# Attention with the values as the stationary operand, row sums from the exponential, and an earlier routing maximum

## The edit

The product of probabilities and values swaps its operands: the values (64 columns) are stationary, the turned probabilities move, and the two heads write to the lower and upper 64 partitions of one result, already turned. The column of ones goes; the row sums come from ScalarE's exponential by its accumulator, VectorE takes reciprocals of them, TensorE spreads those over the partitions with a product against the identity, ScalarE copies the spread rows to SBUF, and VectorE multiplies the result with them, straight into x. The turns and copies of the normalised heads go. The turned probabilities use bank 4 for all groups but 3 and 5. The maximum over all logits is taken after the operands of the second tile and ahead of those of the third, not after both. The rest of the diff, left out here, follows from this: names and counts of semaphores, and the loads of the values without room for the 65th column.

```diff
@@ -126,11 +125,12 @@
-        heads = place("heads", [PART, 2, QT_N, PART], F32)[0]
+        den_rows = place("den_rows", [PART, S], F32)[0]
-        rden = place("rden", [PART, 2, QT_N], F32)[0]
+        sums = place("sums", [PART, 2, 2, QT_N], F32)[0]
+        rden = place("rden", [PART, 2, 2, QT_N], F32)[0]
@@ -164,7 +164,7 @@
         q_lo = share("q_lo", [PART, 2, S], F32R)
         k_hi = share("k_hi", [PART, 2, S], F32R)
         k_lo = share("k_lo", [PART, 2, S], F32R)
-        vv = share("vv", [PART, 2, QT_N, 2, DV], F32)
+        vv = share("vv", [PART, 2, QT_N, 2, D], F32)
         share = region(last_at, y_at + y_size)
         x_last = share("x_last", [PART, KC, PAIR], F32)
         share = region(hh_at, hl_at)
@@ -179,6 +179,7 @@
         bank = [ctx.enter_context(nc.psum_tensor(f"bank{i}", [PART, 512], F32)) for i in range(6)]
         mix_bank = ctx.enter_context(nc.psum_tensor("mix_bank", [PART, 2, 512], F32))
         bank += [mix_bank[:, 0, :], mix_bank[:, 1, :]]
+        mixes = mix_bank[:, :, :].rearrange("p a n -> p (a n)")
 
         scratch = [nc.dram_tensor(f"operands{i}", (PAIR_TILES, PRODUCTS, PART, 4 * TOK), F32, kind="Internal").ap()
                    for i in range(2)]
@@ -235,7 +236,7 @@
 
         def turn_bank(g):
 
-            return bank[4 + (g in (1, 5))]
+            return bank[4 + (g in (3, 5))]
 
         def turn_columns(g):
 
@@ -528,12 +528,13 @@
                 split_pair(m)
                 for n, q in PIECES.get(m, ()):
                     make_operand(n, q)
-            for n in range(1, PAIR_TILES):
-                for q in range(PRODUCTS):
-                    make_operand(n, q)
+            for q in range(PRODUCTS):
+                make_operand(1, q)
 
             pool.wait_ge(sk_pmax, 1)
             nc.gpsimd.partition_all_reduce(sk_max[:, 1:2], sk_max[:, 0:1], PART, REDUCE_MAX).then_inc(sk_gmax, 1)
+            for q in range(PRODUCTS):
+                make_operand(2, q)
 
             with pool.Fori(1, MOE_UNITS) as v:
                 w1_sums(v)
@@ -582,10 +583,11 @@
             def turn_bank_free(n):
 
                 m, g = divmod(n, NG)
-                if g == 5:
-                    pe.wait_ge(*((x_out, 2 * m) if m else copied(1)))
-                elif n >= 2:
-                    pe.wait_ge(*copied(n - 2 if g in (0, 1, 2) else n - 1))
+                if g == 3:
+                    if m:
+                        pe.wait_ge(den_out, m)
+                elif n:
+                    pe.wait_ge(*copied(n - 1 if g in (1, 2) else n - 2))
 
             def turn(n):
 
@@ -602,39 +604,29 @@
 
                 m, g = divmod(n, NG)
                 h, tiles = GROUPS[g]
-                if n == 0:
-                    pe.wait_ge(v_ones, 1)
-                    pe.wait_ge(mix_clear, 1)
                 if g == 0:
                     pe.wait_ge(v_in[m % 2], (m // 2 + 1) * 64)
                 if g == 0 and m:
-                    pe.wait_ge(normed, m)
+                    pe.wait_ge(x_out, m)
                 pe.wait_ge(*copied(n))
                 for j, t in enumerate(tiles):
                     mine = [s for s in pt_slots(g) if s[0] == j]
                     for s, (_, i, rows, col, nq) in enumerate(mine):
-                        last = nc.tensor.matmul(mix_bank[0:nq, h, t * DV:(t + 1) * DV], probsT[0:rows, n % 4, col:col + nq],
-                                                vv[0:rows, m % 2, blocks(t)[i][0], h, :],
+                        last = nc.tensor.matmul(mixes[h * D:(h + 1) * D, QT[t][0]:QT[t][0] + nq],
+                                                vv[0:rows, m % 2, blocks(t)[i][0], h, :], probsT[0:rows, n % 4, col:col + nq],
                                                 start=(s == 0), stop=(s == len(mine) - 1))
                 last.then_inc(mixed, 1)
 
-            def turn_x_tiles(m):
-
-                pe.wait_ge(normed, m + 1)
-                if m < BLOCKS - 1:
-                    pe.wait_ge(*copied(NG * (m + 1) + 1))
-                else:
-                    pe.wait_ge(*copied(ALL - 1))
-                for t in range(QT_N - 1):
-                    last = nc.tensor.transpose(bank[5][:, t * PART:(t + 1) * PART], heads[:, m % 2, t, :], ident[:, :])
-                last.then_inc(x_turned, 1)
-
-            def turn_x_rest(m):
-
-                pe.wait_ge(x_out, 2 * m + 1)
-                rest = S % PART
-                nc.tensor.transpose(bank[5][:, 0:rest], heads[0:rest, m % 2, QT_N - 1, :],
-                                    ident[0:rest, 0:rest]).then_inc(x_turned, 1)
+            def spread_den(m):
+
+                pe.wait_ge(rden_ok, m + 1)
+                pe.wait_ge(*copied(NG * m + NG - 1))
+                for t, (q0, nq, _, _) in enumerate(QT):
+                    to = bank[5][:, q0:q0 + nq] if t < QT_N - 1 else mixes[:, S:S + nq]
+                    for h in range(2):
+                        last = nc.tensor.matmul(to[h * D:(h + 1) * D, :], rden[0:nq, m % 2, h, t:t + 1].to_broadcast([nq, D]),
+                                                ident[0:nq, 0:nq], start=True, stop=True)
+                last.then_inc(den_spread, 1)
 
             def stage(n):
 
@@ -643,14 +635,12 @@
                     score(n // 2 + 2)
                 if n < 0:
                     return
-                if g == 4 and m:
-                    turn_x_rest(m - 1)
                 turn(n)
-                if g == 2 and m:
-                    turn_x_tiles(m - 1)
                 for k in {0: (n - 1,), 3: (n - 3, n - 2, n - 1), 4: (n - 1,), 5: (n - 1,)}.get(g, ()):
                     if k >= 0:
                         mix(k)
+                if g == 0 and m:
+                    spread_den(m - 1)
 
             for n in range(-4, ALL):
                 stage(n)
@@ -760,10 +750,9 @@
             product(0, 0, 0)
             product(0, 0, 1)
             mix(ALL - 1)
+            spread_den(BLOCKS - 1)
             product(0, 0, 2)
-            turn_x_tiles(BLOCKS - 1)
             product(0, 0, 3)
-            turn_x_rest(BLOCKS - 1)
             product(0, 0, 4)
             gate_logits()
             for n in range(5, PER_TILE):
@@ -810,12 +799,16 @@
         @block.scalar
         def _(act):
             def expo(n):
-                g = n % NG
+                m, g = divmod(n, NG)
+                h = GROUPS[g][0]
+                if m >= 2 and g == 0:
+                    act.wait_ge(den_ok, m - 1)
                 act.wait_ge(biased, n + 1)
                 for j, t in enumerate(GROUPS[g][1]):
                     _, nq, _, kw = QT[t]
                     last = nc.scalar.activation(probs[0:nq, n % 4, j, 0:kw], probs[0:nq, n % 4, j, 0:kw], ACT.Exp,
-                                                bias=neg_max[0:nq, n % 4, j:j + 1], scale=-1.0)
+                                                bias=neg_max[0:nq, n % 4, j:j + 1], scale=-1.0,
+                                                accum_out=sums[0:nq, m % 2, h, t:t + 1])
                 last.then_inc(exped, 1)
 
             def turn_out(n):
@@ -826,33 +819,25 @@
                 width = turn_columns(g)
                 nc.scalar.activation(probsT[:, n % 4, 0:width], turn_bank(g)[:, 0:width], ACT.Copy).then_inc(turn_act, 1)
 
-            def x_copy(m, o, w):
-
-                b, p = divmod(m, PAIRS)
-                act.wait_ge(x_turned, 2 * m + 1 + (o > 0))
-                start, end = b * S + o, b * S + o + w
-                while start < end:
-                    t = start // PAIR
-                    stop = min(end, (t + 1) * PAIR)
-                    at = start - (b * S + o)
-                    last = nc.scalar.activation(xT[t][:, p, start - t * PAIR:stop - t * PAIR],
-                                                bank[5][:, at:at + stop - start], ACT.Copy)
-                    start = stop
-                last.then_inc(x_out, 1)
+            def den_copy(m):
+                act.wait_ge(den_spread, m + 1)
+                if m:
+                    act.wait_ge(x_out, m)
+                nc.scalar.activation(den_rows[:, 0:512], bank[5][:, 0:512], ACT.Copy)
+                nc.scalar.activation(den_rows[:, 512:S], mixes[:, S:S + S - 512], ACT.Copy).then_inc(den_out, 1)
 
             def stage(n):
                 m, g = divmod(n, NG)
                 if n >= 1 and (n - 1) % NG not in BY_DVE:
                     turn_out(n - 1)
-                if g == 3 and m >= 1:
-                    x_copy(m - 1, 0, 512)
-                if g == 5 and m >= 1:
-                    x_copy(m - 1, 512, S - 512)
+                if g == 1 and m >= 1:
+                    den_copy(m - 1)
                 if n + 2 < ALL:
                     expo(n + 2)
 
 
             act.wait_ge(consts, CONSTS)
+            act.wait_ge(sums_clear, 1)
             nc.scalar.activation(sk_max[:, 3:4], ident[:, 0:1], ACT.Exp)
             for n in range(-2, ALL):
                 stage(n)
@@ -913,11 +898,10 @@
                     for n in range(SUB):
```

(73 more changed lines are left out.)

## The computation

```python
# attention: q, k, v are (B=4, H=8, S=576, D=64); window 128
scores = scale * np.matmul(q, k.transpose(0, 1, 3, 2))
mask = (rel >= 0) & (rel < window)
scores = np.where(mask, scores + bias[None], -1000000000.0)
scores = scores - np.max(scores, axis=-1, keepdims=True)
attn = np.exp(scores)
attn = attn / (np.sum(attn, axis=-1, keepdims=True) + 1e-09)
x = np.matmul(attn, v).transpose(0, 2, 1, 3).reshape(2304, 512)
# routed experts, E=8, F=1024
logits = x @ w_gate
P = np.exp(logits - logits.max())
for _ in range(8):
    P /= P.sum(1, keepdims=True) + 1e-09
    P /= P.sum(0, keepdims=True) + 1e-09
    P *= N / E
for e in range(E):
    out += P[:, e:e + 1] * (np.maximum(x @ w1[e], 0.0) @ w2[e])
# second layer, d_ff=2048
h = out @ w_in
result = (h * np.cos(h)) @ w_out
```

## The kernel as it stood

| What | Value |
|---|---|
| Time, median of three | 2064.16 us |
| The profiled execution: its own time, its span | 2077.02 us, 2075.2 us |
| TensorE busy (matmul) | 2045.3 us, 99% of the span |
| VectorE, ScalarE, GpSimd busy | 982.6, 686.8, 741.9 us |
| TensorE busy from 100 to 140 us, inside attention | 38.58 of 40 us |
| ScalarE, VectorE busy in the same 40 us | 24.81, 22.43 us |
| Exponential of 128 x 256 on ScalarE (line 817) | 501 ns, 96 of them |
| Copy of turned x, 128 x 512 on ScalarE (line 838), at 181.29 us | 0.60 us |
| TensorE busy from 246.4 to 253.95 us | 0.04 of 7.55 us |

### One profiled run, no edit

One profiled execution on the slowest core, in us unless ns is written; L12 is line 12 of the kernel. 1 busy time (PEld: TensorE's weight loads), 2 busy tenths in 40 slices (PEclk: granted clock), 3 DMA queues, 4 the chain that ended last, 5 costly groups with the idle time before them and its releaser, 6 DMA issues.

```text
span 2075.2 us, 32822 instructions
## 1 busy us (share of the span) xinstructions
PE 2045.3 (99%) x10950; PEld 1840.3 (89%) x10950; DVE 982.6 (47%) x2032; ACT 686.8 (33%) x1537; POOL 741.9 (36%) x705
## 2 busy tenths in 40 slices
PE   8999899999999999999999999999999999999999
PEld 7888788899899899899899899899899898998998
DVE  4554254454343443443443443344344347756666
ACT  4654122222222222222222122122122244655655
POOL 8584541322223031422223032322313498424210
PEclk9999999999999999999999999999999999999999
DMA  3457663644553554554554463554454668735544
GB/s 113 114 176 284 255 272 136 241 193 179 221 226 149 216 227 154 231 212 178 202 232 160 199 250 147 214 230 180 181 232 183 237 269 321 266 153 222 215 167 153
DMA packets 99146, 424.97 MB, mean 205 GB/s; under 512 B 28432, under 2 KB 28432, under 8 KB 93968
## 3 DMA queue, kind: packets, MB, share of 16 engines
q1 hardware_dynamic: 99088, 424.20, 53.5%
HBM read 386.42 MB, written 37.75 MB: 204 GB/s over the span
## 4 chain that ended last, share of the span: by engine, by line
PE 95%; DVE 2%; issue 1%; POOL 1%; DMA 1%; ACT 0%; DVEq 0%; SPq 0%; ACTq 0%; POOLq 0%
PE bank L673 32%; PE bank L690 30%; PE mix_bank L690 15%; PE mix_bank L673 9%; PE mix_bank L616 3%; PE bank L597 2%; PE bank L577 2%; DMA operands<-staged 1%; DVE h_lo L1234 0%; PE bank L629 0%; PE bank L707 0%; POOL staged L476 0%; DVE h_turn L1220 0%; POOL x_sum L467 0%; PE bank L746 0%
## 5 line engine op out<-in xcount | busy, mean ns | idle before, releaser
L673 PE MATMUL bank<-ring,w 128*128 128x384 f32 x3960 | 724.6, 336 | 9.5 <-DVE y L1161 7.5
L673 PEld LDWEIGHTS bank<-ring,w 128*128 128x128 f32 x3960 | 692.8, 188 | 17.0 <-issue 8.6
L690 PE MATMUL bank<-w,h_hi 128*128 128x512 f32 x1920 | 594.3, 391 | 0.0
L864 ACT ACTIVATE h_turn<-bank 128x384 f32<-128x384 f32 x360 | 176.5, 490 | 1010.9 <-PE bank L673 1009.4
L690 PEld LDWEIGHTS bank<-w,h_hi 128*128 128x128 f32 x1920 | 360.3, 188 | 72.7 <-DVE h_lo L1234 0.6
L690 PE MATMUL bank<-w,h_lo 128*128 128x512 f32 x960 | 375.6, 391 | 0.0
L690 PE MATMUL mix_bank<-w,h_hi 128*128 128x512 f32 x960 | 297.3, 391 | 2.3 <-DVE h_lo L1234 2.3
L427 POOL CAST w<-raw 128x512 fp32r<-128x512 f32 x80 | 51.9, 649 | 606.5 <-PE bank L673 606.5
L1140 DVE SCALAR_TENSOR_TENSOR h_lo<-bank,h_hi 128x384 fp32r<-128x384 f32 x288 | 159.6, 554 | 157.7 <-ACT h_hi L869 153.2
L673 PE MATMUL mix_bank<-ring,w 128*128 128x384 f32 x1080 | 216.7, 335 | 0.0
L690 PEld LDWEIGHTS mix_bank<-w,h_hi 128*128 128x128 f32 x960 | 179.3, 188 | 40.4 <-DVE h_lo L1234 4.0
(11 more groups left out here) (121 smaller groups left out, 1907.6 us busy)
## 6 DMA issues: line engine op xcount, KB each, us to landing
ring<-operands SPq DMA_DIRECT2D x420, 768.0 KB, 8.1
operands<-staged SPq DMA_DIRECT2D x42, 768.0 KB, 5.2
raw<-in_wA SPq DMA_DIRECT2D x20, 1024.0 KB, 10.5
raw<-in_wB SPq DMA_DIRECT2D x20, 1024.0 KB, 6.6
k_raw<-in_kT SPq DMA_DIRECT2D x16, 288.0 KB, 3.4
q_raw<-in_qT SPq DMA_DIRECT2D x16, 288.0 KB, 4.7
out<-y SPq DMA_DIRECT2D x18, 256.0 KB, 2.2
vv<-in_v SPq DMA_DIRECT2D x32, 128.0 KB, 2.4
```

Of the source, the lines that this page charges most:

```text
L673: last = nc.tensor.matmul(bank[4 * f + PRODUCT_BANK[i]][:, 0:TOK], w1[:, i, w, c, fs], ring[:, i, x, c, :], start=(c == 0 and s == 0 and i ...
L690: last = nc.tensor.matmul(bank[Y_BANK[SUB * j + n]][:, :], h[:, j, f, ns], w2[:, w, f, :], start=(f == order[0] and s == 0), stop=(f == or ...
L864: nc.scalar.activation(h_turn[:, j, f, :], bank[src][:, 0:TOK], ACT.Copy, scale=scale).then_inc(kept, 1)
```

## Forecast, written ahead of the run

It took TensorE to bound attention and everything behind it, bar one gap. Work of +0.2 and a wait of 0.9 us per pair, 1.1 x 16 = 18 us, plus net 0 for the maximum, gave 2082 us, range 2056 to 2108.

## On the chip

Change in run time: +0.63%.

The kernel after takes 2080.52 us (median of nine, 2077.42 to 2082.32), beside 2064.16 us for the kernel before on the same chip (median of nine, 2062.32 to 2074.89): a ratio of 1.0063, 95% interval 1.0043 to 1.0083, which is 9 to 17 us. It is slower. The executions of the kernel before fall into two groups, 2062 to 2067 us and 2070 to 2078 us. The medians differ by 16.4 us, since the median before lies in the group near 2064 us; the ratio weighs both groups and stands for 13 us. The profiled execution of the kernel before (2077.02 us) is of the group near 2073 us, so the two profiled spans, 2075.2 and 2078.7 us, differ by less than the medians do.

A forecast was written before the change was run, and what follows sets the result against it.

The forecast's parts named there:

- That attention is bound by TensorE, and what its work costs: Attention, per pair of heads: TensorE sets the pace, busy 38.6 of 40 us; its work changes by about +0.2 us.
- the forecast's 112 ns: Attention's product of values: 128 columns take 112 ns, as in the gate's product, if weights load behind the stream.
- That weight loads in line with the stream would cost 1.4 us per block: Attention's product of values, alternative case: about 1.4 us more per pair if loads wait in line, 2100 us and above.
- That the third group's turn waits for ScalarE: Attention: the third group's turn, sharing a bank, needs ScalarE's copy of the second; 0.9 us per pair after slack.
- The term of 18 us for all of attention: Attention, 16 pairs: TensorE's added work and the wait for ScalarE's copy together cost 1.1 us each, 18 us.
- That moving the maximum is worth nothing, with operands later by about 1 us: Gap ahead of the third period: moving the maximum pushes operands back about 1 us; net 0, at best -3.

## Looking back

### Why the prediction was right in its sum: one mechanism right, and two errors that cancel

The change costs 16.4 us by the medians, 13 us by the ratio (1.0063, 1.0043 to 1.0083), and two waits are, within what the runs resolve, the whole of it. One is in attention: TensorE waits for a copy that ScalarE gets to too late, 0.85 us in each steady block of the 16. The other is in GpSimd's queue: the engine stands still for 13.4 us around the maximum over all logits, which now lies ahead of operands that the third period waits for. With the copy of the spread reciprocals put one stage later alone, the kernel took 2072.33 us instead of 2080.52; with the maximum put back alone, 2073.82; with both, 2066.02, where the kernel before took 2065.65 on that chip (ratio 0.9984, 0.9965 to 1.0002).

The forecast was 2082 us, slower. That its sum came within 1.5 us of the measured time is luck in part, as two of its terms were wrong by 7 to 9 us in opposite directions. Point by point:

- **That attention is bound by TensorE, and what its work costs.** Forecast: the product with the values as stationary operand 0.3 us less per block, the turns of the heads 0.55 us less, the spread of reciprocals 1.0 us more; sum +0.2. Measured: the product's 36 instructions took 4.25 us in a block before and 3.71 after, so 0.5 less. The run of 20 takes 1.67 us where the forecast's 112 ns for each gives 2.24, and the short ones, of 64 columns, take 0.51 us for four where it had 0.22. The spread takes 1.02 us for 16 instructions and 0.26 for the four of the last tile, so 1.3. These misses nearly cancel: with the idle time taken off (0.36 us of 9.85 before, 0.85 of 10.44 after), TensorE works 9.49 us in a block before and 9.59 after, so the net is +0.1 us. With the copy of the spread reciprocals one stage later a block takes 9.84 to 9.91 us, 0.24 to 0.30 of it idle.
- **That weight loads in line with the stream would cost 1.4 us per block.** The product did not get dearer at all, but 0.5 us cheaper. Eight instructions for one head alone take 127 ns each, 15 ns more than the 112 that the forecast had for 128 columns, while the profile's record of such a load has a mean of 136 ns; if the 112 hold, most of a load runs beside the stream. The Trainium skill ("TensorE: Matmul & The Clock Gate", LDWEIGHTS) puts a load at its columns over 1.2, in ns; an estimate from that is 53 ns for 64 columns and 107 for 128. The rows have longer ones: a mean of 136 ns for 64 columns after the change, and of 141 to 201 ns for 128 columns, by the product they serve, before it. The short instructions for one head alone, of 64 columns, take 128 ns each too, so there the columns do not set the pace; what does was not tried.
- **That the third group's turn waits for ScalarE.** The mechanism, a shared bank and ScalarE's order, was right. Forecast: 0.9 us per block added. Measured: 0.85 us of idle time ahead of the turn. But TensorE's 0.36 us of idle time in another place of the block is gone, which the forecast did not take off. The wait so adds 0.49 us and the work 0.1, and a block is longer by 0.59 us, 9.4 us for 16. The term of 18 us for all of attention was nearly twice too large; the later copy gives back 8.2. Without the accumulators' read-outs (0.19 us each) the wait is 0.67 us and the block 0.18 us shorter, which shows the same chain from another side.
- **That moving the maximum is worth nothing, with operands later by about 1 us.** This step failed. The forecast gave no sum for its 1 us, and it counted no still time around the maximum that would hold up the operands behind it. In the profile before, GpSimd idles 5.63 us ahead of the maximum and 10.80 us behind it, but there nothing urgent was queued behind. In the new place the idle times are 5.86 and 7.57 us, the ring load goes out 7.1 us later than with the maximum put back (252.69 against 245.60 us), and the price is 6.7 us. The delay is 7.1 and not 13.4 us since GpSimd no longer waits for stores of its operands, 6.4 us in the run with the maximum put back. Moving the maximum alone in the kernel before gave a ratio of 1.0045 (1.0025 to 1.0065), so this is no effect of the new attention. The Trainium skill ("GPSIMD Engine Reference", Instruction dispatch) says that a first call to a freshly loaded kernel pays a load of about 6 us with no visible instruction. The 5.6 to 6.4 us of idle time ahead of the maximum in each trace here agree with that in size; that the maximum is such a call no run shows. That the time behind it is a load of the old code again is a guess; no run took it away.

So the direction and the main mechanism in attention were foreseen, but the sum came out because attention was put 8.6 us too high and the maximum 6.7 us too low.

### What to carry to other kernels

When buffers are reassigned, write down for each writer which copy frees its buffer and what stands ahead of that copy in its engine's order: 0.85 us of waiting per block came from one copy placed in front of another, and one changed line took it away. And before an instruction of another kind is moved in GpSimd's queue, count the idle time on both sides of it in the profile, not its own 0.38 us, and keep whatever the next stage waits for ahead of it, even if another engine then waits for the result.

### What the hardware showed that was not expected

- The maximum over partitions (0.38 us) had still time on both sides in every trace read here: 5.6 to 6.4 us ahead of it, and behind it 7.6 to 8.4 us where operands followed (with one cast in between) and 10.1 to 10.8 us where the next weights did.
- At the start TensorE's instructions ran at twice their later length until about 34 us in all three traces with the old attention (the first long product 4.16 us, later 2.18), and until 21 us or less in the five with the new one, though the granted clock reads 1.00 throughout. With nearly the same time per block, the last long product of values begins at 165.87 us in the run with both edits, and at 172.40 us in the second trace of the kernel before. So part of what the old attention loses here hides part of what the change costs when two single traces are compared. What makes the difference at the start was not tried.
- In the gap ahead of the third period the granted clock falls (0.51 from 252 to 258.4 us in the trace after, then 0.50), the lower of the two levels, 1.2 GHz, after TensorE had stood idle since 249.4 us, and it stays there for the first 3.6 us at least of the work behind it.
- By their rates, instructions for two column halves overlap where they stand near each other in the stream: 16 of 128 columns take 1.02 us where the halves alternate (64 ns each), 20 take 1.67 us over three groups of alternating heads (84 ns), and 8 take 1.02 us for one head alone (127 ns).
